# Attention values in runs of three k-tiles, and both parts of the hash bits in one step

## The edit

A helper runs three k-tiles of value products one after the other. In a pair, steps 1, 4, 7 and 10 each hold such a run, where every step held one k-tile before; the order of the k-tiles is the same. The two parts of the hash bits, one each in steps 4 and 5 before, both stand in step 5. After the last pair, the two last transposes come ahead of the second run of the first half.

```diff
+            def value_run(i, half, kt0, par, warm):
+
+                for kt in range(kt0, kt0 + JH):
+                    values(i, half, kt, par, warm)
+
...
-                    if nxt and t < UNITS + 2:
+                    if nxt and t < UNITS:
                         prep_unit(i + 1, t, 1 - par, tails)
-                    if prev and t < 2:
-                        values(i - 1, 0, 4 + t, 1 - par, prev_warm)
-                    elif prev and t < 8:
-                        values(i - 1, 1, t - 2, 1 - par, prev_warm)
-                    elif t >= 8:
-                        values(i, 0, t - 8, par, warm)
+                    if nxt and t == UNITS + 1:
+                        prep_unit(i + 1, UNITS, 1 - par, tails)
+                        prep_unit(i + 1, UNITS + 1, 1 - par, tails)
+                    if prev and t == 1:
+                        value_run(i - 1, 0, JH, 1 - par, prev_warm)
+                    if prev and t == 4:
+                        value_run(i - 1, 1, 0, 1 - par, prev_warm)
+                    if prev and t == 7:
+                        value_run(i - 1, 1, JH, 1 - par, prev_warm)
+                    if t == 10:
+                        value_run(i, 0, 0, par, warm)
...
-            for t in range(8):
-                if t < 2:
-                    transpose_probs(PAIRS - 1, TILES - 2 + t, True)
-                    values(PAIRS - 1, 0, 4 + t, 1, True)
-                else:
-                    if t == 7:
-                        pe.wait_ge(s.pT0_copied, PAIRS * TILES)
-                        positions(2 * B - 2)
-                    values(PAIRS - 1, 1, t - 2, 1, True)
-                if t == 2:
+            transpose_probs(PAIRS - 1, TILES - 2, True)
+            transpose_probs(PAIRS - 1, TILES - 1, True)
+            value_run(PAIRS - 1, 0, JH, 1, True)
+            for kt in range(J):
+                if kt == J - 1:
+                    pe.wait_ge(s.pT0_copied, PAIRS * TILES)
+                    positions(2 * B - 2)
+                values(PAIRS - 1, 1, kt, 1, True)
+                if kt == 0:
                     tail(PAIRS - 1, 0, [(s.tail_read, PAIRS * 2 - 2)])
```

## The computation

```python
q_bits = (np.einsum('bhsd,dk->bhsk', q, proj) > 0).astype(np.int64)   # k_bits likewise
mask = q_bucket[:, :, :, None] == k_bucket[:, :, None, :]
scores = scale * np.matmul(q, k.transpose(0, 1, 3, 2))
scores = np.where(mask, scores, -1000000000.0)
attn = np.exp(scores - np.max(scores, axis=-1, keepdims=True))
attn = attn / (np.sum(attn, axis=-1, keepdims=True) + 1e-09)
attn_out = np.matmul(attn, v)
...
expert_idx = np.argmax(x @ w_gate, axis=1)      # x: attn_out, heads side by side
h = np.maximum(np.einsum('ecd,edf->ecf', disp, w1), 0.0)
y = np.einsum('ecf,efd->ecd', h, w2)
out[i] = gate_w[i] * y[expert_idx[i], pos[i]]
```

## The kernel as it stood

| | before |
|---|---|
| median of 3 runs | 508.66 us (508.45 to 510.49) |
| span of the profiled execution (its own device time is not listed) | 505.2 us |
| PE busy | 473.0 us, 94% |
| PEld busy | 355.5 us, 70% |
| DVE busy | 337.8 us, 67% |
| ACT busy | 269.8 us, 53% |
| PE in the chain that ended last | 82% |
| DVE in the chain that ended last | 6% |
| mean granted TensorE clock | 0.979 |

### Profiler output for the unedited kernel

How to read it: one execution, slowest core, us unless ns; L and a number is a source line. 1 busy time by engine, 2 the same in 40 slices (tenths; PEclk the granted TensorE clock), 3 DMA queues, 4 the chain that set the end, 5 groups by cost and what they waited for, 6 DMA issues and landing times.

```text
span 505.2 us, 8872 instructions
## 1 busy us (share of the span) xinstructions
PE 473.0 (94%) x2988; PEld 355.5 (70%) x2989; DVE 337.8 (67%) x794; ACT 269.8 (53%) x550; POOL 40.7 (8%) x58
## 2 busy tenths in 40 slices
PE   5499899999999999999999967999999999999994
PEld 2176566767667666675666635998989898989893
DVE  2077577767768777779777584858586776768641
ACT  2067466665666656665666442737364554647330
POOL 7100000000000000000022040010100000010101
PEclk9989899999999999999999979999999999999998
DMA  5858355595566759735624227375755748393300
GB/s 135 191 121 199 70 127 125 171 215 161 124 148 189 169 131 325 183 129 121 189 102 147 91 85 273 114 272 195 249 205 208 250 153 307 109 346 105 144 1 28
DMA packets 59213, 83.44 MB, mean 165 GB/s; under 512 B 29936, under 2 KB 32752, under 8 KB 59185
## 3 DMA queue, kind: packets, MB, share of 16 engines
q1 hardware_dynamic: 56624, 75.55, 51.8%
q0 software_dynamic: 2560, 7.52, 4.3%
HBM read 47.24 MB, written 16.81 MB: 127 GB/s over the span
## 4 chain that ended last, share of the span: by engine, by line
PE 82%; DVE 6%; SPq 4%; DMA 4%; issue 1%; POOL 1%; ACT 1%; POOLq 0%; DVEq 0%; ACTq 0%
PE score_ps L1021 18%; PE score_ps L1036 18%; PE score_ps L878 14%; PE pv_ps L906 13%; PE pT_ps L891 10%; DMA hi_mask<-mask_rows 2%; SPq L264 2%; PE prep_ps L848 2%; PE prep_ps L918 2%; PE prep_ps L838 2%; DVE negmax L618 2%; PE pT_ps L1006 1%; PE prep_ps L919 1%; SPq L268 1%; DVE probsT L632 1%
## 5 line engine op out<-in xcount | busy, mean ns | idle before, releaser
L618 DVE TENSOR_REDUCE negmax<-score_ps 128x1 f32<-128x768 f32 x96 | 91.8, 956 | 61.0 <-PE score_ps L878 57.8
L466 ACT ACTIVATE probs<-score_ps,exp_bias,exp_scale 128x768 f32<-128x768 f32 x96 | 95.3, 992 | 10.6 <-DVE exp_bias L622 4.5
L478 ACT ACTIVATE probsT<-pT_ps 128x384 f32<-128x384 f32 x96 | 47.0, 490 | 84.5 <-PE pT_ps L891 83.4
L906 PE MATMUL pv_ps<-probsT,v_in 128*64 128x384 f32 x384 | 82.5, 511 | 0.7 <-ACT xT_half L486 0.7
L891 PE MATMUL pT_ps<-ident,probs 128*128 128x128 f32 x576 | 79.4, 274 | 2.4 <-DVE probsT L632 2.3
L891 PEld LDWEIGHTS pT_ps<-ident,probs 128*128 128x128 f32 x576 | 68.8, 142 | 8.0 <-issue 5.0
L878 PE MATMUL score_ps<-hi_mask 128*128 128x384 f32 x192 | 60.4, 396 | 9.1 <-POOLq L398 6.7
L878 PEld LDWEIGHTS score_ps<-hi_mask 128*128 128x128 f32 x192 | 29.5, 194 | 54.8 <-issue 54.8
L545 ACT ACTIVATE w_hi<-w_raw 128x512 fp32r<-128x512 f32 x64 | 40.0, 625 | 35.1 <-PE score_ps L1036 35.1
L632 DVE COPY probsT<-pT_ps 128x384 f32<-128x384 f32 x96 | 52.9, 551 | 2.1 <-PE pT_ps L891 2.1
L1036 PE MATMUL score_ps<-w_hi,h_hi 128*128 128x512 f32 x128 | 51.0, 399 | 0.0
(11 more groups left out here) (131 smaller groups left out, 612.8 us busy)
## 6 DMA issues: line engine op xcount, KB each, us to landing
w_raw<-in_moe_w SPq DMA_DIRECT2D x16, 2048.0 KB
dispatch<-zero_row SPq DMA_DIRECT2D x6, 1028.0 KB, 5.5
lo_hi<-low_high SPq DMA_DIRECT2D x15, 384.0 KB, 4.7
lo_hi<-high_low SPq DMA_DIRECT2D x15, 384.0 KB, 6.0
slots<-dispatch SPq DMA_DIRECT2D x8, 514.0 KB, 3.7
q_in<-in_q SPq DMA_DIRECT2D x32, 96.0 KB, 2.6
k_in<-in_k SPq DMA_DIRECT2D x16, 192.0 KB, 3.1
v_in<-in_v SPq DMA_DIRECT2D x8, 384.0 KB, 3.9
```

The lines of the kernel that those rows point to most:

```text
L466: act.activation(probs[:, t % NP, :].rearrange("p (a c) -> p a c", a=2), score_ps[t % 2][:, :, 0:HALF], ACT.Exp, bias=exp_bias[:, t:t + 1] ...
L478: act.activation(probsT[:, j // JH, h, JH:J, (j % JH) * P:(j % JH + 1) * P], pT_ps[1][:, 0:HALF].rearrange("p (a c) -> p a c", a=JH), ACT. ...
L618: ve.tensor_reduce(negmax[:, t:t + 1], score_ps[t % 2][:, :, 0:HALF], AX.XY, ALU.max, negate=True).then_inc(s.max_done, 1)
L906: last = pe.matmul(pv_ps[D * h:D * h + D, 0:HALF], v_in[:, par, h, kt, :], probsT[:, half, h, kt, :], start=(kt == 0), stop=(kt == J - 1))
```

## Expected

TensorE bounded the kernel before; VectorE was to take back nearly all of its saving of about 15 us. Pairs of 32.7 us against 32.8 and a drain loss of about 0.5 us gave 507.5 us, range 501 to 513.

## Measured

New time over old: 1.0069, so slower.

The changed kernel takes 512.82 us (median of 7 runs, 511.30 to 515.07) against 508.59 us before (7 runs, 506.60 to 510.49). The ratio is 1.0069, with a 95% interval of 1.0044 to 1.0094: it is slower by 0.7%.

The account below looks back on a forecast made before the run.

Parts of the forecast that it names:

- What TensorE saves: In each pair, fewer value visits save 1.8 us and joined hash bits 0.1 us; about 15 us over eight pairs.
- That VectorE would take over: In steps without values, VectorE needs 1.68 us (maximum, small operations, copy) against 1.46 us of TensorE work.
- the return of the two score buffers: In two short steps, a score bank returns after about 3.35 us, against 2.92 us for the steps.
- the walk through three steps at a time: Three steps followed through TensorE's and VectorE's queues: 7.2 us against 7.05 plain; per pair 32.7 us against 32.8.
- 0.5 us lost behind the last pair: In the drain after the last pair, the change loses about 0.5 us.
- The strongest way to slower: VectorE's lag over two short steps delays each value run 0.3 us more, 32 times, near 516 us; slower: chance 0.26.

## Review

### Why the prediction was right in its mechanism and wrong in its sum

**The main cause.** The change took work from TensorE, and VectorE's pace in the steps without values took more back. VectorE has to take each score tile's maximum before it copies out transposed probabilities, and TensorE's next transposes wait for that copy. Two runs show it together. With the maximum cut to half of each row, and so VectorE shorter by 0.4 us per step, the changed kernel takes 498.67 us instead of 512.82; the same cut in the kernel before leaves it at 508.48 us. Between 54 and 300 us the transposes of the changed kernel wait 13.4 us for VectorE's copies (35 waits), with the cut 2.1 us (7 waits), in the kernel before 1.1 us (3 waits). The cut also lets the exponential begin earlier, so the two runs show VectorE's time per step as the cause; that it acts through the copy rather than through the return of the score buffer is read from the waits, which name the copy.

**What TensorE saves: right in its terms.** I took 2.16 us for a run of three k-tiles, 1.8 us less work per pair for the values and 0.1 us for the hash bits, some 15 us in all if TensorE stayed the bound. The run took 2.09 us, and score products took 0.90 us behind value products, 0.80 us behind the products of a tail and 0.70 us behind transposes (with the maximum cut also 0.86 to 0.88 us). With the maximum cut in both kernels the change is worth 9.8 us. That it is not 15 is explained in part: even then the chain goes through VectorE's masks, maximum and copy in steps 5 to 7 (135.85 to 138.22 us in that trace).

**That VectorE would take over: right.** I put VectorE's part of a step at 0.96 us for the maximum, about 0.17 us for the small operations and 0.55 us for the copy, 1.68 us in sum, against 1.46 us of TensorE work in a step without values. The trace shows this chain (0.97 us, then a copy that ends 1.69 us after the maximum began, at 148.60 against 146.91), and TensorE idle in front of the transposes. I had named a second limit, the return of the two score buffers (3.35 us from a buffer's scores to the end of their exponential, against 2.92 us for two short steps). It did not show: between 54 and 310 us none of TensorE's waits is put down to an exponential.

**How much it would take: wrong, and the step that failed is the walk through three steps at a time.** A pair has 12 steps, one per score tile. I followed groups of three of them, two short ones and one with a run of values, through the queues of TensorE and VectorE. It gave 32.7 us for a pair against 32.8 before, and a kernel 1 us faster at 507.5 us. (The terms that I stated, eight pairs 0.1 us shorter and 0.5 us lost behind the last pair, add up to only 0.3 us less than 508.66, unless the rounding of 32.7 and 32.8 hides the rest.) By the starts of the scores of step 5 in the chain of waits (137.08, 171.08 and 204.19 us), two pairs took 34.00 and 33.11 us; before, both took 32.8. These are the scores with which the groups of the second of these pairs begin, and the next pair's step 5:

```profile
171.08 0.90 PE score_ps L878 x4
...
179.96 0.91 PE score_ps L878 x4
...
188.21 0.80 PE score_ps L878 x4
...
196.39 0.91 PE score_ps L878 x4
...
204.19 0.90 PE score_ps L878 x4
```

Group by group (8.1 us for steps 8 to 10 is what the other three leave of 32.7):

| steps | the walk | measured (starts in the chain) |
|---|---|---|
| 5 to 7, with hash bits and masks | 8.55 | 8.88 (171.08 to 179.96) |
| 8 to 10, with a tail | 8.1 | 8.25 (179.96 to 188.21) |
| 11 to 1, with a tail | 8.3 | 8.18 (188.21 to 196.39) |
| 2 to 4 | 7.75 | 7.80 (196.39 to 204.19) |

Steps 5 to 7 and 8 to 10 were sized too small, by 0.5 us together, about as much as the pair misses. The term left out is the price of the wait itself. I let TensorE go on as soon as VectorE's copy ended, with 0.66 us for six transposes. The trace has 0.14 us from the end of the copy to the first transpose, and 0.84 us for six transposes that start from a wait, so each such wait on the chain costs about 0.3 us more than the walk allowed. In steps 5 to 7 this is the whole miss. The walk's figure there comes out again from 0.90 (scores), 0.66 (transposes), 1.47 (both hash parts), 0.61 and 0.42 (bits and masks), 1.68 (maximum to copy), 0.66 (transposes) and 2.16 us (run), 8.56 in all. On the chain VectorE's stretch took 2.79 us where these terms give 2.71, the run 2.09 for 2.16, the hand-off 0.14 for nothing and the transposes 0.84 for 0.66. In steps 8 to 10 the chain holds the same 0.14 us and 0.85 us for the transposes, but the miss is only 0.15 us, so something else was sized too large there; which term is not known.

**A second cost that the walk did not hold.** The pair of 34.00 us holds the jump back to the start of the loop over pairs. Its steps 11 to 1 took 9.04 us (154.25 to 163.29) against 8.18 in the pair without a jump. VectorE's timeline there, in both pairs, shows the logits of the second tail, which open a pair (start us, us, instruction [idle before <-releaser]):

```profile
157.58 0.21 DVE L729 TENSOR_TENSOR logit_h<-prep_ps,inv_sum 128x48 f32 x1 [0.55 <-issue]
157.74 0.56 DVE L735 TENSOR_TENSOR x_tok<-prep_ps,inv_sum 128x384 f32 x1
...
190.65 0.21 DVE L729 TENSOR_TENSOR logit_h<-prep_ps,inv_sum 128x48 f32 x1
190.78 0.56 DVE L735 TENSOR_TENSOR x_tok<-prep_ps,inv_sum 128x384 f32 x1
```

At the jump VectorE idles 0.55 us with nothing that it is seen to wait for, and 0.23 us likewise just before it, ahead of the product for `x_tok` at 154.89 us. Before, this lay in its slack (a pair took 32.8 us with the jump or without); now VectorE is on the path, and the jump is paid. The loop over pairs jumps back once. With the value runs alone, the hash bits left in two steps, the pair with the jump took 1.3 us more than before and its neighbours 0.6 to 0.7 us. With the maximum cut the same 0.55 us of idle time stand at the jump, but its pair took 31.78 us between neighbours of 31.57 and 31.74: the jump cost nothing where VectorE had slack. No run took the jump out.

By the starts of their first exponentials, and for the last by its last exponential, the eight pairs take 0.4, 1.1, 0.4, 1.1, 0.4, 0.4, -0.2 and 0.2 us more than before, 3.7 of the 4.4 us between the two spans; the jump is in the fourth of these. Of the rest, 0.1 us lies ahead of the first exponential and 0.6 us behind the last one, close to the 0.5 us that I had put down for that stretch.

**What stays open.** Part of the 4.4 us between the two spans may be this one execution. After the first pair TensorE waits 2.9 us for a transfer; then the granted clock is 0.50 from 54 to 60 us, the level of 1.2 GHz, and it is back at 2.4 GHz only within the next 6 us. In the kernel before, after a wait of 2.3 us, it was 0.73 on average and full from 60 us on. The length of the wait does not explain this: with the maximum cut, waits of 3.1 us (kernel before) and 3.6 us (changed kernel) were followed by 0.74 and 0.72, and full clock from 60 us. The pair behind the wait took 1.1 us more than before. With the value runs alone the clock in that stretch was 0.72, and the pair took 0.5 us more than before, so about 0.6 us is not shown to belong to the change. The loss as a whole does not hang on the clock: at a mean granted clock of 0.979 or 0.980, three runs of the changed kernel took 511.82 to 513.22 us and nine of the kernel before 507.40 to 509.80 us.

**The risk that I named.** The strongest way to slower was that VectorE's lag delays each value run by a further 0.3 us, for 516 us. It is what happened, in little more than half the size: 4.2 us, where 516 us would have been 7.4. I gave slower by more than 0.5% a chance of 0.26, too little for a sum that balanced two differences of some 15 us to within 1 us. That 512.82 us lies just inside my range of 501 to 513 us is owed to the range's width; the sum pointed the other way.

### What to carry to other kernels

Grouping visits of one kind saves what entering and leaving them costs, but it also makes short and long steps; the engine with slack on average can only use that slack if buffers let it work ahead, and here two score buffers and single transpose banks do not seem to; no run with more buffers was made, so that part is an argument. Before grouping, set the shortest new step against the other engines' time per step, not the means over the stage, and price every new wait with its hand-off and its restart. A test that shortens the suspected engine in both kernels settles such a question in one pair of runs.

### What the runs showed of the hardware

A single value tile costs 0.80 us on the chain, further ones inside a run (2.09 - 0.80) / 2 = 0.645 us, and score products cost 0.90 us behind value products, 0.80 us behind the products of a tail and 0.70 us behind transposes (0.70 or 0.86 to 0.88 us with the maximum cut). So entering a stretch of value products costs 0.16 us, the difference of 0.80 and 0.645, and leaving it up to 0.2 us on the scores that follow. The value products write 64 of the 128 output partitions at a time, the scores and transposes all of them. The Trainium skill (TensorEngine Tiling (Array Packing), section Tiling Modes, Key Properties) states that changing the tiling mode drains TensorE. The trace agrees in sign, with the 0.16 us; no run here separates such a drain from other costs of the change between the two kinds of product.

A wait for another engine costs more than its idle time. The idle time holds 0.14 us from the end of VectorE's copy to the first transpose. Beyond it, the six transposes take 0.84 us of the chain instead of 0.66. In the timeline they last nearly the same, 0.84 us after a wait (143.04 us in the changed kernel) and 0.82 us in a stream (146.08 us in the kernel before); but in the stream they start 0.16 us before the score products ahead of them end, by the profile's modelled ends, and after a wait that overlap is lost. It is booked as busy time, so the 13.4 us of waits understate what VectorE takes.

The windows after the first pair, first two of the kernel before and then three of the changed kernel (stretch, length, PE busy, PEclk, DMA share, GB/s):

```profile
54.00:60.00 6.00, 5.83 (x30) 0.73 0.60 135
66.00:260.00 194.00, 193.74 (x1272) 1.00 0.64 166
```

```profile
54.00:60.00 6.00, 5.48 (x22) 0.50 0.59 135
60.00:66.00 6.00, 5.81 (x36) 0.94 0.00 0
66.00:260.00 194.00, 182.49 (x1259) 1.00 0.64 166
```

From 66 us on the clock stays full, though in this stretch TensorE now waits 30 times for VectorE's copies, 11.1 us in all and up to 0.7 us at a time (182.49 of 194 us busy, 193.74 before). So short waits of this kind do not cost clock here. In all six profiled executions a single wait of 1.9 to 3.6 us for a transfer, at the end of the first pair, is followed by a stretch at 0.50.
